# Attention of a fused kernel in whole-row-tile steps, with half of the query copies on VectorE and the low parts of expert 0 on GpSimd

**Trace summary.** The page is one execution under the profiler, slowest core; times in us unless marked ns, Lnnn a source line. Parts: engine busy times, 40 slices in busy tenths (PEclk is TensorE's granted clock), DMA queues, the critical chain, the costliest instruction groups (busy, mean ns, idle before and its releaser), DMA issues.

```text
span 1105.8 us, 19594 instructions
## 1 busy us (share of the span) xinstructions
PE 1078.0 (97%) x5911; PEld 877.4 (79%) x5912; DVE 918.4 (83%) x1844; ACT 594.0 (54%) x1060; POOL 259.6 (23%) x191
## 2 busy tenths in 40 slices
PE   6999999899999999999999999999999999999997
PEld 4777777688888888888788888888888888888885
DVE  6788888769999999999859979869977986987975
ACT  6888888323232323232356756546655665655663
POOL 1022111255767666465200001002001002000101
PEclk9999999999999999999999999999999999999999
DMA  8999771289887879697330010010010002000000
GB/s 200 242 298 277 183 200 45 78 265 292 270 282 265 287 238 311 204 319 262 113 135 1 1 40 39 1 39 38 0 39 38 0 0 77 0 0 10 29 1 39
DMA packets 155755, 142.54 MB, mean 129 GB/s; under 512 B 106160, under 2 KB 122032, under 8 KB 154672
## 3 DMA queue, kind: packets, MB, share of 16 engines
q0 software_dynamic: 27584, 92.48, 24.2%
q1 hardware_dynamic: 127824, 49.19, 17.7%
q10 hardware_dynamic: 288, 0.13, 0.0%
HBM read 118.70 MB, written 23.32 MB: 128 GB/s over the span
## 4 chain that ended last, share of the span: by engine, by line
PE 70%; DVE 8%; ACT 1%; DMA 1%; issue 1%; POOL 0%; POOLq 0%; ACTq 0%; DVEq 0%
PE bank L1177 23%; PE bank L1179 23%; PE bank L1178 23%; DVE bank L1698 1%; DVE poly L1804 1%; DVE poly L1802 1%; PE bank L1249 1%; DVE poly L1817 1%; DVE gl L1826 1%; DVE quot_a L1796 0%; DVE quot_a L1820 0%; DVE quot_a L1811 0%; DVE w_lo L1772 0%; DMA routed_x<-xt,slot_now 0%; DVE quot_b L1820 0%
## 5 line engine op out<-in xcount | busy, mean ns | idle before, releaser
L1698 DVE STREAM_TRANSPOSE bank<-hbuf 32x256 f32<-32x256 f32 x464 | 211.5, 456 | 27.1 <-ACT hbuf L781 20.1
L499 POOL TENSOR_TENSOR w_lo<-stage,w_hi 128x2048 fp32r<-128x2048 f32 x32 | 147.6, 4613 | 68.7 <-DMA w_hi<-in_moe_w_dram 34.4
L1177 PE MATMUL bank<-w_hi,gh 128*128 128x512 f32 x384 | 150.5, 392 | 0.3 <-DVE gl L1826 0.3
L1177 PE MATMUL bank<-x2Th,w_hi 128*128 128x512 f32 x384 | 149.5, 389 | 0.5 <-DVE poly L1804 0.5
L1179 PE MATMUL bank<-w_hi,gl 128*128 128x512 f32 x384 | 149.5, 389 | 0.0
L1178 PE MATMUL bank<-w_lo,gh 128*128 128x512 f32 x384 | 149.5, 389 | 0.0
L1179 PE MATMUL bank<-x2Th,w_lo 128*128 128x512 f32 x384 | 149.4, 389 | 0.0
L635 POOL DMA_INDIRECT out_dram<-stage,ids x24 | 29.6, 1235 | 510.2 <-ACT stage L895 494.4
L1178 PE MATMUL bank<-x2Tl,w_hi 128*128 128x512 f32 x384 | 149.4, 389 | 0.0
L1177 PE MATMUL bank<-w_hi,xTh 128*128 (+1 forms) x240 | 93.4, 389 | 0.3 <-DVE xTl L1610 0.3
L1177 PE MATMUL bank<-w_hi,hTh 128*128 x240 | 93.5, 389 | 0.0
(11 more groups left out here) (228 smaller groups left out, 2219.3 us busy)
## 6 DMA issues: line engine op xcount, KB each, us to landing
w_hi<-in_moe_w_dram POOLq DMA_DIRECT2D x32, 1024.0 KB, 7.3
stage<-in_moe_w_dram POOLq DMA_DIRECT2D x32, 1024.0 KB, 8.5
routed_y<-ybuf SPq DMA_DIRECT2D x31, 256.0 KB, 3.9
xg<-routed_x SPq DMA_DIRECT2D x122, 64.0 KB, 4.6
x<-routed_y SPq DMA_DIRECT2D x6, 1056.0 KB, 5.1
kraw<-in_k_dram SPq DMA_DIRECT2D x24, 256.0 KB, 4.3
qraw<-in_q_dram SPq DMA_DIRECT2D x24, 256.0 KB, 4.6
vraw<-in_v_dram SPq DMA_DIRECT2D x24, 256.0 KB, 4.1
```

Source lines behind the costliest of these rows:

```text
L499: pool.tensor_tensor(w_lo[:, at:at + CH], stage[:, c % 2, :], w_hi[:, at:at + CH].bitcast(F32), ALU.subtract).then_inc(chunk_ready, 1)
L1177: pe.matmul(dst, lhs_hi, rhs_hi, start=first, stop=False)
L1698: ins = dve.transpose(HB_ps[q // 2][r * QD:(r + 1) * QD, :, q % 2 * QD:(q % 2 + 1) * QD], rows)
```

**Timings so far.**

| what | before |
|---|---|
| time, median of 3 | 1106.95 us |
| the profiled execution's own time | 1107.41 us |
| span of its profile | 1105.8 us |
| TensorE busy | 1078.0 us, 97% |
| VectorE busy | 918.4 us, 83% |
| ScalarE busy | 594.0 us, 54% |
| GpSimd busy | 259.6 us, 23% |
| granted TensorE clock, mean | 0.998 |
| probabilities copied, a tile | two copies on VectorE (639 ns each in the mean), two on ScalarE (555 ns) |

**Task.**

```python
scores = q @ k.T / sqrt(D) + bias        # bias: -slope[h] * distance, masked outside window/globals
a = exp(scores - max);  a /= sum(a) + 1e-9
x = (a @ v) as (3072, 512)
logits = x @ w_gate;  e = argmax(logits);  gate = softmax(logits)[e]
x[rows of e] = gate * (relu(x[rows of e] @ w1[e]) @ w2[e])
h = x @ w_in
g = (a0 + a1*h + a2*h**2 + a3*h**3) / (1 + |b0|*|h| + |b1|*h**2 + 1e-6)
out = g @ w_out
```

**Modification.** The half steps become whole steps `t` of one tile (eight heads). Within a step TensorE does both halves' scores, then the logits of the tile two back, then all transposes, then both halves' weighing of the tile one back. Keys and queries are turned into the bank that also takes the weighed values (`O_ps`), so the weighing waits until the next queries are copied out. Query copies of every second tile from tile 4 on go to VectorE (ten, against three before). The 16 low parts of expert 0 are made by GpSimd, two at a time behind a scatter. The logits of a tile wait until the rows of the tile before it are normalised. The code for other windows changes only in form.

```diff
+        STEPS = range(-1, NT + 2)
+        def tile_at(t):
+            return t if 0 <= t < NT else None
+        def rank_at(t):
+            n = (t - 4) // 2
+            return n if t % 2 == 0 and 0 <= n < LAST // 2 else None
+        def pick_at(t):
+            n = (t - 3) // 2
+            return n if t % 2 == 1 and 0 <= n < LAST // 2 else None
         def dve_query(t):
-            return t > QT and t % QT == 1
...
+            return t >= 4 and t % 2 == 0
...
+            def low_parts(c, pieces):
+                pool.wait_ge(chunk_in[c % 2], 16 * (c // 2 + 1))
+                pool.wait_ge(hi_in[c], 16)
+                for n in pieces:
+                    at = c * CH + n * CH // 4
+                    ins = pool.tensor_tensor(w_lo[:, at:at + CH // 4], stage[:, c % 2, n * CH // 4:(n + 1) * CH // 4],
+                                             w_hi[:, at:at + CH // 4].bitcast(F32), ALU.subtract)
+                    if n == 3:
+                        ins.then_inc(chunk_ready, 1)
+            LOW_AT = {(1, 0): (0, 0), (1, 2): (0, 2), (1, 4): (1, 0), (2, 0): (1, 2), (2, 2): (2, 0), (2, 4): (2, 2), (3, 0): (3, 0),
+                      (3, 2): (3, 2)}
...
+                    if (b, i) in LOW_AT:
+                        c, n = LOW_AT[b, i]
+                        low_parts(c, (n, n + 1))
+                        if n == 2 and c < 2:
+                            next_part(c + 2)
...
                 own = kslots[:, :, i * KS + GL:(i + 1) * KS]
-                act.activation(own, X_ps[:, :].rearrange("p (j n) -> p j n", j=H // 2), ACT.Copy).then_inc(kt_sb, 1)
+                act.activation(own, O_ps[:, :].rearrange("p (j n) -> p j n", j=H // 2), ACT.Copy).then_inc(kt_sb, 1)
...
                 act.wait_ge(qt_ps, b * QT + i + 1)
-                src = X_ps if later(b) or i > 0 else PT_ps[1]
+                src = O_ps if later(b) or i > 0 else X_ps
...
             def act_steps():
-                for u in range(-2, NU + 9):
-                    key, query, row = tile_of(u + 2), tile_of(u + 1), tile_of(u - 5)
+                for t in STEPS:
+                    key, now, prev, row = tile_at(t + 1), tile_at(t), tile_at(t - 1), tile_at(t - 2)
                     if row is not None:
                         evac_o(*divmod(row, QT))
-                    if query is not None and u not in (1, 3) and not dve_query(query):
-                        evac_q(*divmod(query, QT))
                     if row == LAST:
                         evac_logits(*divmod(LAST, QT))
                         normalise_last()
-                    if 0 <= u - 1 < NU:
-                        exps(u - 1, (0, 1))
-                    if u in (1, 3):
-                        evac_q(*divmod(query, QT))
-                    if row == LAST - 1:
-                        evac_pt(u - 2)
-                    if row is not None and row < LAST:
+                        continue
+                    if prev is not None:
+                        exps(2 * prev + 1, range(4))
+                    if t == 1:
+                        scale_window()
+                    if row is not None:
                         evac_logits(*divmod(row, QT))
-                    if 0 <= u - 1 < NU:
-                        exps(u - 1, (2, 3))
-                    if u == 1:
-                        act.wait_ge(dist_ready, 1)
-                        for h in range(H // 2, H):
-                            mul = act.activation(bias[:, h, :], tmpw[:, 3, :], ACT.Copy, scale=slope(h))
-                        mul.then_inc(bias_ready, 1)
-                    if 0 <= u - 2 < NU and row != LAST - 1:
-                        evac_pt(u - 2)
-                    if query is not None and query % QT <= 1:
-                        copy_lead(*divmod(query, QT))
                     if key is not None:
                         evac_k(*divmod(key, QT))
+                    if prev is not None:
+                        evac_pt(2 * prev)
+                    if now is not None:
+                        exps(2 * now, (0,))
+                    if key is not None and not dve_query(key):
+                        evac_q(*divmod(key, QT))
+                    if prev is not None:
+                        evac_pt(2 * prev + 1)
+                    if now is not None:
+                        exps(2 * now, (1, 2, 3))
+                    if key is not None and key % QT <= 1:
+                        copy_lead(*divmod(key, QT))
...
+            def turn_key(t):
+                b, i = divmod(t, QT)
+                pe.wait_ge(kq_in[i], 32 * (b + 1))
+                if t >= 3:
+                    pe.wait_ge(ot_sb, t - 2)
+                turn_into(O_ps, "k", b, i)
+            def turn_query(t):
+                if t > 0:
+                    pe.wait_ge(kt_sb, t + 1)
+                turn_into(O_ps if t > 0 else X_ps, "q", *divmod(t, QT))
...
                         pe.wait_ge(ot_sb, t)
+                    if t + 2 < NT:
+                        pe.wait_ge(qt_sb, t + 3)
...
                 else:
-                    x_bank_free(pe, "x", b, i, full)
+                    pe.wait_ge(lg_read, b * QT + i + 1)
...
-                x_bank_free(pe, "g", b, i, full)
+                if full:
+                    x_bank_free(pe, "g", b, i)
+                elif b * QT + i == LAST:
+                    pe.wait_ge(lg_read, LAST)
+                elif b * QT + i > 0:
+                    pe.wait_ge(x_ready, b * QT + i)
...
             def pe_steps():
-                for u in range(-2, NU + 9):
-                    key, row, pair = tile_of(u + 2), tile_of(u - 5), rank_at(u)
-                    if 0 <= u < NU:
-                        scores(u)
-                    if u in (1, 3):
-                        turn("q", *divmod(tile_of(u + 1), QT))
+                for t in STEPS:
+                    key, now, prev, row, pair = tile_at(t + 1), tile_at(t), tile_at(t - 1), tile_at(t - 2), rank_at(t)
+                    if now is not None:
+                        scores(2 * now)
+                        scores(2 * now + 1)
                     if row is not None:
                         logits_of(*divmod(row, QT))
-                    if 0 <= u - 2 < NU - 1:
-                        turn_probs(u - 2)
                     if row == LAST:
                         turn_x(*divmod(LAST, QT))
-                    if row == LAST - 1:
-                        weigh(u - 3)
+                        turn_logits(*divmod(LAST, QT))
+                        idle_while_picking()
+                        route_rank(*divmod(LAST // 2, QT // 2))
+                        continue
+                    if key is not None:
+                        turn_key(key)
+                    if prev is not None:
+                        turn_probs(2 * prev)
+                    if key is not None:
+                        turn_query(key)
                     if pair is not None:
                         pe.wait_ge(lt_sb, row + 1)
                         route_rank(*divmod(pair, QT // 2))
                     if row is not None:
                         turn_logits(*divmod(row, QT))
-                    if row == LAST:
-                        idle_while_picking()
-                        route_rank(*divmod(LAST // 2, QT // 2))
-                    if key is not None:
-                        turn("k", *divmod(key, QT))
-                    if 0 <= u - 3 < NU - 1 and row != LAST - 1:
-                        weigh(u - 3)
-                    if u == NU:
-                        turn_probs(NU - 1)
-                    if row == LAST - 1:
-                        weigh(NU - 1)
-                    if row is not None and row < LAST:
+                    if prev is not None:
+                        turn_probs(2 * prev + 1)
+                    if row is not None:
                         turn_x(*divmod(row, QT), n=pair)
-                    if key is not None and not 0 <= u <= 2:
-                        turn("q", *divmod(key, QT))
+                    if prev is not None:
+                        weigh(2 * prev)
+                        weigh(2 * prev + 1)
...
             def evac_q(b, i):
                 dve.wait_ge(qt_ps, b * QT + i + 1)
-                dve.tensor_copy(qT[:, i % 2, :, :], X_ps[:, :].rearrange("p (j n) -> p j n", j=H // 2)).then_inc(qt_sb, 1)
-            def maxes(u):
+                src = O_ps if isinstance(b, int) else X_ps
+                dve.tensor_copy(qT[:, i % 2, :, :], src[:, :].rearrange("p (j n) -> p j n", j=H // 2)).then_inc(qt_sb, 1)
...
+            def maxes(u, heads=range(4)):
...
-                for m in range(4):
+                for m in heads:
...
+                if heads[-1] < 3:
+                    return
...
-            def low_part(c, n):
-                if n == 0:
-                    dve.wait_ge(chunk_in[c % 2], 16 * (c // 2 + 1))
-                    dve.wait_ge(hi_in[c], 16)
-                at = c * CH + n * CH // 4
```

(123 more changed lines are left out.)

**Forecast.** The prediction took TensorE to bound the attention (busy 39.13 of 40 us). Saving at most 12 us on product changes, less a third to a half, left 6 to 7 us: 1100.5 us predicted, range 1090 to 1109.

**After the run.** Slower: a run takes 1.4% more time than it did.

The changed kernel takes 1122.13 us in the median of four executions (1120.42 to 1123.24), against 1106.92 us before: a ratio of 1.0135 (95% interval 1.0118 to 1.0153), 15 us slower. The profiled execution took 1120.42 us, with a span of 1118.8 us, 13.0 us longer than before.

The account below looks back on a forecast made before the run.

Parts of the forecast that it names:

- frees slack, not time: VectorE in attention: loses 16 low parts (10.5 us), gains about seven query copies (near 5 us); not the bottleneck, so no time gained.
- Fewer changes between kinds of product: TensorE in attention: nine changes per tile become four, each 0.10 us; saves 0.5 us per tile, 12 us at most.
- a third to a half would be lost behind VectorE: Attention: share of the 12 us lost to weighing waiting for a probability copy behind VectorE work, and to the drain.
- The fill: Start of the attention's pipeline: the prediction gives no term for it.
- The drain: End of the attention: claimed as long as before, counted within the third to a half of 12 us lost.
- The forecast's way to the slow side: Attention: weighing waits about 1 us for VectorE every second step, giving 1112 us; chance of over 0.2% slower 0.24.
- the tile of 8.30 us that was read: Attention: one tile's first scores to the next's, 122.49 to 130.79; taken as 199 us for 24 tiles.
- the forecast gain of 6 to 7 us: Whole kernel: what is left of 12 us after a third to a half is lost; 1107 less 6.5 us.

**Why the prediction was wrong.**

**The main cause.** The low parts of the first expert, moved to GpSimd, hold VectorE up for 1.9 to 3.2 us, eight times, and TensorE waits for what stands behind on VectorE. Putting them on GpSimd in the kernel before, with nothing else changed, costs 20 us (1127.9 us, 1.0174 of before); taking them off GpSimd in the changed kernel brings it to 0.9989 of before, from 1.0135. Leaving them on GpSimd, but in small pieces with a wait after each, brings it to 0.9958 (1103.1 us). In the seven pairs ahead of the last, TensorE's wait itself is 1.45 to 2.53 us.

**The step that failed.** The prediction said that VectorE loses 10.5 us of low parts and gains 5 us of query copies, and that this "frees slack, not time". It priced the moved work at nothing on GpSimd. VectorE's busy time rose by 18.3 us instead: a scaling of a 128x4 tile, 170 ns before, lasts until GpSimd's pair of subtractions ends. Steps with such a pair take 8.9 to 11.5 us, the others, from tile 2 on, 7.3 to 8.1 us. The prediction looked at the busy share of each engine alone and not at one engine holding up another.

What stalls is not chance. In the attention VectorE's scaling (input and output both in the on-chip buffer, SBUF) and a comparison of two buffer tiles were held. Not every instruction that stays in the buffer is: beside the last pair two reductions of one buffer tile keep their lengths, and the comparison behind them is held. Later in the same changed kernel a GpSimd subtraction of 4.61 us runs beside VectorE's transposes and a subtraction that reads the accumulator, and these keep their lengths too (a transpose takes 0.46 us in the mean beside such a subtraction and without one):

```profile
218.05 2.51 POOL L548 TENSOR_TENSOR w_lo<-stage,w_hi 128x512 fp32r<-128x512 f32 x2
218.23 0.28 DVE L1481 TENSOR_REDUCE xt<-lgw 128x8 f32<-128x64 f32 x1
...
218.54 0.17 DVE L1491 TENSOR_REDUCE small<-xt 128x2 f32<-128x16 f32 x1
218.75 1.86 DVE L1493 TENSOR_TENSOR small<-xt,small 128x16 f32<-128x16 f32 x1
...
322.76 4.61 POOL L483 TENSOR_TENSOR w_lo<-stage,w_hi 128x2048 fp32r<-128x2048 f32 x1 [6.72 <-DMA w_hi<-in_moe_w_dram]
323.37 1.86 DVE L1712 STREAM_TRANSPOSE bank<-hbuf 32x256 f32<-32x256 f32 x4 [0.66 <-ACT hbuf L785]
325.13 0.67 DVE L1626 TENSOR_TENSOR xTl<-bank,xTh 128x512 fp32r<-128x512 f32 x1
```

The Trainium skill, "SBUF — State Buffer", section "Who interferes with whom", says that VectorE and GpSimd share a pair of buffer ports as an exclusive lock, that a tensor_scalar in a two-port mode needs it, as does a tensor_tensor with two buffer inputs against a GpSimd instruction that reads the buffer, and that one with a single buffer input outside those modes does not. The traces agree as to which instructions are held: 3.07 us for the scaling, 2.98 us for the comparison of two buffer tiles (in the kernel before with the low parts on GpSimd), 0.17 us for a reduction, and 0.67 us for the subtraction that reads the accumulator. The mode in which the scaling ran, and the lock itself, no trace shows.

**The step that held, with its size.** Fewer changes between kinds of product do save TensorE time, as forecast. In the trace of before, tiles 3 to 11, the starts of two transposes lie 109 ns apart in the median and those across a change between weighing and transposes 203 ns; five changes fewer make 0.47 us, near the 0.5 us per tile that was counted "at most". With the query copies back on ScalarE the steps from tile 3 to tile 11 are 0.68 us shorter than before (7.48 against 8.16 us); what saves the other 0.2 us stays open. The changed kernel kept 0.41 us of it (7.75 us), so the guess that a third to a half would be lost behind VectorE was near the mark there. The query copies are where it is lost: 8.03 us against 7.53 us for the same step. Over the whole kernel, leaving them on ScalarE is worth 0.6% (1.0135 to 1.0076).

**The fill** was put at nothing. From the scores of tile 0 to those of tile 3, while the pipeline of whole steps fills, the changed kernel takes 21.2 us against 20.1 us. So of the 3.3 us saved from tile 3 to tile 11 only 2.2 us are left up to there (85.4 to 83.2 us).

**The drain** was taken as no longer than before. From the last tile's scores to the last scatter it takes 20.3 us before and 23.0 us with whole steps and the low parts on VectorE, 2.7 us more. One wait of TensorE there, 2.08 us for rows that VectorE normalises, is new; in the drain of the kernel before no wait of TensorE for another engine is over 0.4 us. In the changed kernel, which has the last two pairs of low parts there, the drain takes 25.4 us.

**The sum.** By the stretches of the trace, the changed kernel gains 2.2 us up to tile 11, loses 9.8 us from there to tile 23 and 5.1 us in the drain: 12.7 us, beside 13.0 us by the spans. The forecast's way to the slow side, TensorE waiting about 1 us for VectorE in every second step, had the right pair of engines and the wrong reason: the waits are 2 us and come with GpSimd's pairs. Its own sum did not reach 1112 us either: 1 us in every second step is 0.5 us per tile, which eats the gain and no more. A third to a half off 12 us leaves 6 to 8 us, where 6 to 7 were counted. And the tile of 8.30 us that was read is one of the longer ones: the mean from tile 11 to 23 is 8.08 us.

**Without the stalls** the forecast gain of 6 to 7 us would still have been too large. With the low parts on GpSimd in small pieces with waits the kernel gains 4.6 us (1103.1 against 1107.7 us). With the low parts on VectorE none is shown: 1106.4 us, and the interval of its ratio, 0.9977 to 1.0001, reaches 1. By its trace it gains 2.0 us up to tile 11 and 2.0 us from there to tile 23, and the drain takes back 2.7 us. So the low parts were not free on VectorE either: from tile 11 to 23 they cost 2.6 us against the kernel with small pieces and waits (95.0 against 92.4 us), all of it in steps without a query copy.

**What to carry to other kernels.**

Work moved to an idle GpSimd is not free for VectorE: before moving it, list the VectorE instructions that will run beside it, and look in a trace for those that grow. Here these were scalings from buffer to buffer and `tensor_tensor` instructions with both inputs in the buffer; reductions, and instructions that read the accumulator, kept their lengths. A held instruction may be tiny; what counts is what stands behind it in its queue, here the probability copy that TensorE needs. If the work has to be on GpSimd, cut it small and let each piece wait for the end of the one ahead: here that turned 1.0135 of the time before into 0.9958. Cutting alone gave 1.0186.

**What the runs showed of the hardware.**

In these runs VectorE did not get in between GpSimd subtractions that followed one another without a pause. Eight pieces of 128x128 without waits held VectorE's scaling for 3.51 us, and with a wait between any two the same scaling took 0.49 us (1129.1 and 1103.1 us for the kernels). The Trainium skill, "SBUF — State Buffer", section "Who interferes with whom", has the lock held "for the whole instruction"; the measurement goes further, since VectorE stayed held across the boundaries of back-to-back instructions of 128x128. Whether the lock is never given up there, or VectorE loses it each time, no run shows.

A wait on VectorE can also cost TensorE's clock. Windows of the kernel after (the stretch and its us; busy us and instructions of TensorE, its weight load, VectorE, ScalarE and GpSimd; granted clock; busy share and GB/s of the DMA engines):

```profile
150.00:152.00 2.00, 0.20 (x2) 0.20 (x3) 1.97 (x5) 1.12 (x4) 1.70 (x3) 1.00 0.04 17
152.00:154.00 2.00, 1.84 (x20) 1.46 (x20) 1.90 (x8) 1.95 (x7) 0.71 (x1) 0.89 0.67 156
154.00:156.00 2.00, 2.00 (x22) 2.00 (x21) 1.79 (x12) 0.00 (x0) 0.00 (x0) 0.50 1.24 396
156.00:158.00 2.00, 2.00 (x30) 1.48 (x26) 1.22 (x7) 1.42 (x5) 0.00 (x0) 0.76 1.02 372
```

After a stretch with 0.20 us of products on TensorE the granted clock falls to 0.50, its lower level (1.2 of 2.4 GHz). That step takes 11.50 us, where steps with a pair and the clock at 1 take 10.30 and 10.46 us. Another step with a pair takes 9.88 us at a granted clock of 0.83 in its mean, where the step six tiles ahead of it took 8.86 us at 1.00. So some 2 us of the 13 are the clock's in this execution, an estimate from these steps. It fell in these two of the steps with a pair only; what decides that stays open. The four executions differ with it: 1120.4 and 1121.1 us at a mean clock of 0.996, 1123.2 us twice at 0.993.
